# One decay scan per group with resets in the data, a first phase in half groups, and a new order of the early work

### Which function is being tuned?

```python
def _attn_ref(q, k, v, alpha):
    B, H, S, D = q.shape
    state = np.zeros((B, H, D, D), dtype=np.float32)
    y = np.zeros_like(q)
    for t in range(S):
        state = alpha[:, :, t, :, None] * state + np.einsum('bhd,bhe->bhde', k[:, :, t], v[:, :, t])
        y[:, :, t] = np.einsum('bhd,bhde->bhe', q[:, :, t], state)
    return y

def _moe_ref(x, w_in, w_out):        # d_model 384, d_ff 2048
    h = x @ w_in
    g = h * np.cos(h)
    return g @ w_out

def _moe2_ref(x, w1, w2, w3, w_out): # d_model 384, d_ff 768
    h = np.maximum(np.maximum(x @ w1, x @ w2), x @ w3)
    return h @ w_out
```

### Which lines change?

A group's alphas, of all four batches and both halves, become one row of 528 columns, in which a zero stands at the start of each half. One scan (multiply by alpha, add `starts`, which is one at these places and zero elsewhere) replaces eight scans of 63 or 64 columns, and gives the product that `half_mid` held. The clearing of k_split moves from DVE to POOL, ahead of POOL's first multiplications; POOL's masks and the clearing of the state move behind them. The keys of groups 0 and 1 are made, copied and waited for in halves of two batches. The early orders of DVE, ACT and POOL change: scans, reciprocals, masks of scores, rounding of weights and low parts of weights. In the first dense pass POOL's multiplications for groups 3 and 4 no longer stand back to back. In the second pass the copy that frees the accumulators of the first (`copy_half`) stands ahead of the `turn` of tile 2, and not behind its cosine.

```diff
 FILL = ((0, 0), (0, 1), (0, 2)), ((0, 3), (1, 0), (1, 1)), ((1, 2), (1, 3))
+RESETS = (0, HALF + 1)
+D_LO, D_HI = slice(0, HALF), slice(HALF + 2, CHUNK + 2)
+DW = CHUNK + 4
+RAWW = 2 * TOK + BATCH * DW
 QUAD = 32
...
 w_lo = sb("w_lo", [P, TILES1 * W1COLS], fp32r)
-raw = sb("raw", [P, 2, 3, BATCH, CHUNK])
+raw = sb("raw", [P, 2, RAWW])
+raw_qk = raw[:, :, 0:2 * TOK].rearrange("p s (c b n) -> p s c b n", c=2, b=BATCH)
+raw_alpha = raw[:, :, 2 * TOK:]
 v_all = sb("v_all", [P, 2, BATCH, 3, PAIR_E])
-decay = sb("decay", [P, 2, BATCH, CHUNK])
+decay = sb("decay", [P, 2, BATCH, DW])
 to_mid = sb("to_mid", [P, 2, BATCH])
-half_mid = sb("half_mid", [P, BATCH])
 from_mid = sb("from_mid", [P, 2, PAIRS, BATCH])
 k_dec = sb("k_dec", [P, 2, BATCH, CHUNK])
-ones = sb("ones", [P, HALF])
+ones = sb("ones", [P, 1])
+starts = sb("starts", [P, BATCH * DW])
 ident = sb("ident", [P, ROWS])
...
         wait(sp, "qk_done", g - 1)
-        wait(sp, "mid_done", g - 1)
+        wait(sp, "scan_done", g - 1)
         for hf, row in ((0, 0), (1, 64)):
...
 def _(pool):
-    nc.gpsimd.memset(raw[QUAD:64, 1, 0:2], 0.0)
-    nc.gpsimd.memset(raw[QUAD:64, 1, 2], 1.0).then_inc(S["pads_pool"], 1)
+    nc.gpsimd.memset(raw[QUAD:64, 1, 0:2 * TOK], 0.0)
+    nc.gpsimd.memset(raw_alpha[QUAD:64, 1], 1.0).then_inc(S["pads_pool"], 1)
     pool.wait_ge(S["init_dve"], 2)
...
                             base=0, pattern=[[-1, ROWS]], channel_multiplier=1).then_inc(S["init_pool"], 1)
-    pool.wait_ge(S["init_pool"], 1)
-    for h in range(2):
...
-    nc.gpsimd.memset(state[:], 0.0).then_inc(S["init_pool"], 1)
+    for rr, at in ((slice(0, 64), HALF), (slice(64, P), 0)):
+        pool.wait_ge(S["init_pool"], 1)
+        if at == 0:
+            pool.wait_ge(S["split_pads"], 1)
+        nc.gpsimd.memset(k_split[rr, :, :, :, at:at + HALF].rearrange("p s b h n -> p (s b) h n"),
+                         0.0).then_inc(S["split_pads"], 1)
+    pool.wait_ge(S["split_pads"], 2)
+    def masks():
+        pool.wait_ge(S["init_pool"], 1)
+        for h in range(2):
+            rr = slice(h * HALF, (h + 1) * HALF)
+            nc.gpsimd.affine_select(out=mask[rr, 0:HALF], in_=mask[rr, 0:HALF],
+                                    compare_op=ALU.is_ge, fill=0.0, base=0, pattern=[[-1, HALF]],
+                                    channel_multiplier=1).then_inc(S["init_pool"], 1)
+            pool.wait_ge(S["init_pool"], 2 * h + 2)
+            nc.gpsimd.affine_select(out=mask[rr, HIGH_AT], in_=mask[rr, HIGH_AT],
+                                    compare_op=ALU.is_ge, fill=0.0, base=0, pattern=[[1, HALF]],
+                                    channel_multiplier=-1).then_inc(S["init_pool"], 1)
+            pool.wait_ge(S["init_pool"], 2 * h + 3)
+        nc.gpsimd.memset(state[:], 0.0).then_inc(S["init_pool"], 1)
     lo, hi, R = slice(0, HALF), slice(HALF, CHUNK), slice(0, ROWS)
...
         s, g = p % 2, 4 * a + p
-        pool.wait_ge(S["scan_done"], BATCH * (g + 1))
+        pool.wait_ge(S["scan_done"], g + 1)
         wait(pool, "inc_done", BATCH * (g - 1))
-        mul(q_dec[R, s, :, hi], raw[R, s, 0, :, hi], decay[R, s, :, hi], ALU.mult)
-        return mul(k_dec[R, s, :, lo], raw[R, s, 1, :, lo], decay[R, s, :, lo], ALU.mult)
-    def mul_inverse(a, p):
+        mul(q_dec[R, s, :, hi], raw_qk[R, s, 0, :, hi], decay[R, s, :, D_HI], ALU.mult)
+        return mul(k_dec[R, s, :, lo], raw_qk[R, s, 1, :, lo], decay[R, s, :, D_LO], ALU.mult)
+    def mul_inverse(a, p, b=slice(0, BATCH), done="qk_done"):
         s, g = p % 2, 4 * a + p
-        pool.wait_ge(S["inv_done"], BATCH * (g + 1))
-        mul(q_dec[R, s, :, lo], raw[R, s, 0, :, lo], inv_decay[R, s, :, lo], ALU.mult)
-        mul(k_dec[R, s, :, hi], raw[R, s, 1, :, hi], inv_decay[R, s, :, hi], ALU.mult).then_inc(S["qk_done"], 1)
-    def decay_qk(a, p):
-        mul_decay(a, p)
-        mul_inverse(a, p)
+        pool.wait_ge(S["inv_done"], BATCH * g + b.stop)
+        mul(q_dec[R, s, b, lo], raw_qk[R, s, 0, b, lo], inv_decay[R, s, b, lo], ALU.mult)
+        mul(k_dec[R, s, b, hi], raw_qk[R, s, 1, b, hi], inv_decay[R, s, b, hi], ALU.mult).then_inc(S[done], 1)
     def low_weights(k):
...
     mul_decay(0, 0).then_inc(S["qk_pool"], 1)
+    masks()
     mul_decay(0, 1)
+    mul_inverse(0, 1, slice(0, 2), "qk_half1")
     low_weights(0)
-    mul_inverse(0, 1)
+    mul_inverse(0, 1, slice(2, BATCH))
     low_weights(1)
...
     low_weights(4)
-    low_weights(5)
+    mul_inverse(0, 2)
     for i in range(TILES1):
-        if i == 7:
-            decay_qk(0, 3)
-        if i == 12:
-            decay_qk(1, 0)
         g_low(i)
-        if i == 0:
-            mul_inverse(0, 2)
-        if i in (2, 3):
-            low_weights(4 + i)
+        if i in (0, 2, 3):
+            low_weights({0: 5, 2: 6, 3: 7}[i])
+        if i in (4, 9):
+            mul_decay(*{4: (0, 3), 9: (1, 0)}[i])
+        if i in (7, 12):
+            mul_inverse(*{7: (0, 3), 12: (1, 0)}[i])
     def step(c, s, attend, prepare_next, half):
...
     act.wait_ge(S["init_pool"], 1)
+    def copy_keys(s, b, done):
+        for rr, at in ((slice(0, 64), slice(0, HALF)), (slice(64, ROWS), slice(HALF, CHUNK))):
+            last = nc.scalar.activation(k_split[rr, s, b, :, at],
+                                        k_dec[rr, s, b].rearrange("d b (h n) -> d b h n", h=2), ACT.Copy)
+        last.then_inc(S[done], 1)
     def split_keys(a, p):
...
         wait(act, "s_done", BATCH * (g - 1))
-        for rr, at in ((slice(0, 64), slice(0, HALF)), (slice(64, ROWS), slice(HALF, CHUNK))):
-            last = nc.scalar.activation(k_split[rr, s, :, :, at],
-                                        k_dec[rr, s].rearrange("d b (h n) -> d b h n", h=2), ACT.Copy)
-        last.then_inc(S["split_done"], 1)
+        copy_keys(s, slice(0, BATCH), "split_done")
+    def split_first(p, part):
+        if part:
+            act.wait_ge(S["qk_done"], p + 1)
+            copy_keys(p, slice(2, BATCH), "split_done")
+        else:
+            act.wait_ge(S["qk_pool"], 1)
+            act.wait_ge(S[f"qk_half{p}"], 1)
+            copy_keys(p, slice(0, 2), "split_half")
     def turn(t, half):
...
         nc.scalar.activation(g_hi[:, odd, at], gated[:, cols], ACT.Copy).then_inc(S["ghi_done"], 1)
-    split_keys(0, 0)
-    act.wait_ge(S["init_pool"], 6)
+    split_first(0, 0)
+    split_first(0, 1)
     high_weights(0)
     high_weights(1)
+    act.wait_ge(S["init_pool"], 6)
     first_state(0)
+    first_state(1)
     high_weights(2)
-    split_keys(0, 1)
-    first_state(1)
+    split_first(1, 0)
+    x_high0(0)
     first_state(2)
+    split_first(1, 1)
     first_state(3)
-    x_high0(0)
+    first_state(4)
     high_weights(3)
-    first_state(4)
-    high_weights(4)
     first_state(5)
-    high_weights(5)
     first_state(6)
     x_high0(1)
+    high_weights(4)
     first_state(7)
+    high_weights(5)
     high_weights(6)
...
             g_high(i - 1, True)
+        if i in (2, 8, 14):
+            split_keys(*{2: (0, 2), 8: (0, 3), 14: (1, 0)}[i])
         cosines(i, True)
-        if i == 2:
-            split_keys(0, 2)
-        if i == 8:
-            split_keys(0, 3)
-        if i == 14:
-            split_keys(1, 0)
         if 7 + i < TILES1:
...
                     g_high(t - 1, half)
+            if half and i == 2:
+                act.wait_ge(S["acc_done"], TILES1)
+                low_ready(act, TILES1 - 1)
+                copy_half(0).then_inc(S["x2_half"], 1)
             turn(t, half)
...
                 split_high(0, 0, i - 4)
-            if half and i == 2:
-                act.wait_ge(S["acc_done"], TILES1)
-                low_ready(act, TILES1 - 1)
-                copy_half(0).then_inc(S["x2_half"], 1)
         if attend:
...
 def _(dve):
-    nc.vector.memset(raw[QUAD:64, 0, 2], 1.0).then_inc(S["pads_done"], 1)
-    nc.vector.memset(raw[QUAD:64, 0, 0:2], 0.0).then_inc(S["pads_done"], 1)
-    nc.vector.memset(decay[:, :, :, 0], 1.0)
+    nc.vector.memset(raw_alpha[QUAD:64, 0], 1.0).then_inc(S["pads_done"], 1)
+    nc.vector.memset(raw[QUAD:64, 0, 0:2 * TOK], 0.0).then_inc(S["pads_done"], 1)
     nc.vector.memset(ones[:], 1.0).then_inc(S["init_dve"], 1)
...
     nc.vector.memset(mask[:], 1.0).then_inc(S["init_dve"], 1)
-    for rr, at in ((slice(0, 64), HALF), (slice(64, P), 0)):
-        last = nc.vector.memset(k_split[rr, :, :, :, at:at + HALF].rearrange("p s b h n -> p (s b) h n"), 0.0)
-    last.then_inc(S["split_pads"], 1)
-    dve.wait_ge(S["init_dve"], 1)
+    nc.vector.memset(starts[:], 0.0).then_inc(S["starts_done"], 1)
+    dve.wait_ge(S["starts_done"], 1)
+    for at in RESETS:
+        nc.vector.memset(starts.rearrange("p (b n) -> p b n", n=DW)[:, :, at], 1.0).then_inc(S["starts_done"], 1)
+    dve.wait_ge(S["starts_done"], 3)
     R = slice(0, ROWS)
-    def scan(a, p, b):
+    def scan(a, p):
         s, g = p % 2, PAIRS * a + p
-        if b == 0:
-            if isinstance(a, int) and g == 0:
```

(118 more changed lines are left out.)

18 lines of the change are left out of this document (4 added, 14 removed).

### Where does the old version spend its time?

One profiled execution on the slowest core, in us unless ns is written; L12 is line 12 of the kernel. 1 busy time (PEld: TensorE's weight loads), 2 busy tenths in 40 slices (PEclk: granted clock), 3 DMA queues, 4 the chain that ended last, 5 costly groups with the idle time before them and its releaser, 6 DMA issues.

```text
span 866.2 us, 15682 instructions
## 1 busy us (share of the span) xinstructions
PE 830.0 (96%) x5446; PEld 758.2 (88%) x5446; DVE 606.4 (70%) x1270; ACT 428.8 (50%) x929; POOL 228.6 (26%) x258
## 2 busy tenths in 40 slices
PE   3688899999999999999999999999999999999998
PEld 3588899888888888888888878889999999999998
DVE  8689787777777777777776467757666566556454
ACT  3676777544444445444544356646344444334333
POOL 6565465333333332333333213210000000000000
PEclk9789999999999999999999999999999999999999
DMA  8633224222222213222213001120101010100001
GB/s 252 197 100 79 54 79 111 82 51 49 58 84 55 56 55 92 55 56 56 59 61 137 2 37 55 66 99 2 37 37 38 38 37 36 36 0 36 1 38 37
DMA packets 13780, 54.35 MB, mean 63 GB/s; under 512 B 1968, under 2 KB 2480, under 8 KB 13712
## 3 DMA queue, kind: packets, MB, share of 16 engines
q1 hardware_dynamic: 12992, 49.55, 19.7%
q0 software_dynamic: 720, 3.93, 1.1%
HBM read 44.04 MB, written 9.44 MB: 62 GB/s over the span
## 4 chain that ended last, share of the span: by engine, by line
PE 49%; DVE 1%; ACT 1%; issue 0%; POOL 0%; DVEq 0%; ACTq 0%
PE h_ps L1348 4%; PE score L1348 4%; PE h_ps L1350 4%; PE h_ps L1349 4%; PE score L1350 4%; PE score L1349 4%; PE h_ps L1244 2%; PE h_ps L1246 2%; PE h_ps L1245 2%; PE acc_pair L1244 2%; PE acc_pair L1246 2%; PE acc_pair L1245 2%; PE acc_pair L1329 1%; PE acc_pair L1330 1%; PE acc_pair L1328 1%; PE acc_last L1245 1%
## 5 line engine op out<-in xcount | busy, mean ns | idle before, releaser
L443 POOL TENSOR_TENSOR work<-work 128x512 f32<-128x512 f32 (+1 forms) x91 | 108.2, 1188 | 283.2 <-DVE work L961 259.3
L592 ACT ACTIVATE work<-work 128x512 f32<-128x512 f32 (+1 forms) x112 | 63.7, 569 | 143.1 <-POOL work L443 121.3
L1244 PE MATMUL h_ps<-x_hi,w_hi 128*128 128x512 f32 (+1 forms) x282 | 111.9, 397 | 2.2 <-DVE x_lo L891 1.1
L947 DVE TENSOR_TENSOR work<-work,h_ps 128x512 f32<-128x512 f32 (+1 forms) x94 | 58.6, 623 | 76.1 <-ACT work L592 75.7
L1246 PE MATMUL h_ps<-x_lo,w_hi 128*128 128x512 f32 (+1 forms) x282 | 104.8, 371 | 0.0
L1245 PE MATMUL h_ps<-x_hi,w_lo 128*128 128x512 f32 (+1 forms) x282 | 104.2, 370 | 0.0
L833 DVE RECIPROCAL inv_decay<-decay 112x128 f32<-112x128 f32 x96 | 90.3, 943 | 0.4
L599 ACT ACTIVATE g_hi<-work 128x512 fp32r<-128x512 f32 (+1 forms) x112 | 63.4, 566 | 44.4 <-DVE work L947 39.1
L1244 PE MATMUL acc_pair<-g_hi,w_hi 128*128 128x512 f32 (+1 forms) x224 | 82.7, 369 | 1.5 <-POOL g_lo L451 1.2
L1245 PE MATMUL acc_pair<-g_hi,w_lo 128*128 128x512 f32 (+1 forms) x224 | 81.6, 364 | 0.0
L1246 PE MATMUL acc_pair<-g_lo,w_hi 128*128 128x512 f32 (+1 forms) x224 | 81.5, 364 | 0.0
(11 more groups left out here) (225 smaller groups left out, 2447.0 us busy)
## 6 DMA issues: line engine op xcount, KB each, us to landing
v_all<-val SPq DMA_DIRECT2D x24, 576.0 KB, 3.7
raw<-qka SPq DMA_DIRECT2D x46, 288.0 KB, 4.7
block_out<-x SPq DMA_DIRECT2D x6, 768.0 KB, 5.9
x_in<-block_out SPq DMA_DIRECT2D x6, 768.0 KB, 4.3
raw<-wb SPq DMA_DIRECT2D x12, 384.0 KB, 3.0
out<-raw POOLq DMA_DIRECT2D x5, 768.0 KB, 3.5
stage_own<-wa SPq DMA_DIRECT2D x6, 384.0 KB, 7.6
x<-wa SPq DMA_DIRECT2D x6, 384.0 KB, 6.0
```

Source lines behind the costliest of these rows:

```text
L443: nc.gpsimd.tensor_tensor(frac[:, cols], turns[:, cols], whole[:, cols], ALU.subtract).then_inc(S["frac_done"], 1)
L592: nc.scalar.activation(cosine[:, cols], frac[:, cols], ACT.Sin, scale=-TURN if half and t < POOL_FRAC else TURN).then_inc(S["cos_done"], 1)
L947: nc.vector.tensor_tensor(gated[:, cols], cosine[:, cols], h, ALU.mult).then_inc(S["g_done"], 1)
L1244: mm(ps, w_hi[:, w_at], xh, start=first, stop=False, skip_group_check=shared)
```

### How fast was the old version?

| | before |
|---|---|
| time, median of 3 runs | 867.58 us (867.17 to 868.38) |
| profiled execution, its time | 867.87 us |
| its span | 866.2 us |
| PE busy | 830.0 us (96%) |
| DVE busy | 606.4 us (70%) |
| ACT busy | 428.8 us (50%) |
| POOL busy | 228.6 us (26%) |

### What was predicted before the run?

PE was taken to bound the kernel nearly everywhere behind the first 110 us. Terms of 3 + 2.5 + 0.5 + 1.5 + 1.5 = 9.0 us, all on PE's path, led to a forecast of 858.6 us, range 852 to 866 us.

### Did it help?

New time over old: 0.9911, so faster.

The changed kernel takes 859.68 us (859.01 to 861.18 in 4 runs), the kernel before 867.49 us beside it. The ratio is 0.9911, with an interval from 0.9894 to 0.9928. The prediction was 858.6 us. The profiled execution has a span of 857.6 us, 8.6 us less than before, and PE is busy for 825.7 us in place of 830.0.

The account below looks back on a forecast made before the run.

Parts of the forecast that it names:

- The start, 3 us: At the kernel's start, where PE waits 13.0 us for keys: PE's first matmul comes about 3 us earlier.
- Keys of group 1 and x_lo, 3 us: First phase: 2.5 us back from PE's other 6.0 us of key waits, 0.5 of the 2.8 us wait for x_lo.
- The copy of the accumulators, 1.5 of 2.7 us: First phase: the copy of the accumulators ahead of the turn takes back 1.5 of 2.7 us.
- POOL's multiplications apart, 1.5 us: First dense pass, 60 to 70 and 80 to 90 us: POOL's four multiplications apart cost perhaps 1.5 us less in all.
- The steady steps, nothing: Steady steps: PE bounds and DVE has slack, so nothing is counted for the single scan.
- way to a slower kernel: Steady steps: one long scan holds DVE, PE loses about 0.5 us at some 20 scans; 872 us, chance of slower 0.06.

### Why was the prediction right, and where its sum was off?

The time was forecast at 858.6 us and measured at 859.7, with a ratio to the kernel before of 0.9911 (0.9894 to 0.9928). The main cause of the gain is the first phase, in which PE's waits fell from 30.1 to 23.0 us in all, above all by 3.0 us at the first matmul, 2.1 at a rounding on DVE (x_lo) and 2.7 at a copy of accumulators. PE also runs less of this phase at the lower granted clock. The trace shows a lead of 10.1 us when the phase is over, of which 8.6 us are left at the end. That PE is bound elsewhere and the gain lies in its first waits was right. The single terms were right in part, and that the sum came so near is luck: errors of either sign cancelled, and some 2.5 us come from a cause that no term had.

- **The start, 3 us.** The forecast held that PE's first matmul would come 3 us earlier. It came at 10.05 us in place of 13.05. With the keys of group 0 whole again it came at 12.74 us and the kernel took 862.7 us; with the clearing of k_split back on DVE it came at 11.17 us and the kernel took 861.7 us. This term was sized right, and a later start shows at the end in full.
- **Keys of group 1 and x_lo, 3 us.** The size was right and the place was misread. At the first tile of the dense layer the lead had grown from 3.0 to 5.4 us. The forecast put 2.5 us of this down to keys of group 1, as the cause of 6.0 us of waiting. But the kernel before waited only 0.47 us for these; the rest of the 6.0 us were 3.1 us for group 2 and 2.3 us for group 3, later, in the dense pass. The 3.1 us are gone in the changed kernel, at the price of 1.5 us more for low parts from POOL, and the wait for group 3 is 2.9 us. The growth of the lead is mainly the wait for x_lo, with 2.1 us taken back and not 0.5: a scan of 63 columns that stood ahead of this rounding took 2.62 us beside POOL, and the diff puts that work behind it. With group 1 alone whole again in the new order the kernel took 866.8 us, 7.1 us more, since PE then waited 3.4 us for these keys and worked at a granted clock of 0.66 on average from 20 to 30 us, where it had 1.00. That is what the halves are worth in the new order and not what they won over the old one. The forecast read waits only and had no term for the clock. In the first 110 us the kernel before lacks 10.2 us of full granted clock and the changed one 3.4 us.
- **The copy of the accumulators, 1.5 of 2.7 us.** Too small. With this copy alone put back behind the cosine the kernel took 862.5 us, 2.9 us more. The wait of 2.7 us vanished whole.
- **POOL's multiplications apart, 1.5 us.** The size isn't settled, and the mechanism was misread. The forecast had PE wait for a low part behind these multiplications from 60 to 70 and from 80 to 90 us. In the kernel before it waited there 2.3 us for the keys of group 3 and 2.0 us for masked scores, and only 0.4 us for a low part. With the multiplications back together the kernel took 860.4 us, 0.7 us more, within the spread of the runs, and lost 1.2 us in the stretch around the second of them.
- **The steady steps, nothing.** Wrong. The scan of 1.25 us at the second tile of each step held up the rounding there, and PE waited 1.1 us for a state in each of four steps. With the scan moved by one tile, to where DVE sits idle for 2.8 us, the kernel took 855.7 us, 4.0 us less than the changed one. The forecast had this as its way to a slower kernel, with 0.5 us at each of some 20 scans; it happened at one scan in a step and not at all of them. The argument that DVE has slack failed, because its slack of a step didn't lie at that tile.
- **Addresses, which no term had.** The new and resized tiles move PE's operands by 2,100 bytes. The kernel before, with 2,100 unused bytes at this place and nothing else, took 865.2 us, against 867.5 to 868.1 for the kernel before in the sets of runs. So 2 to 3 of the 7.8 us are the move of the operands and not the schedule.

The new schedule with the operands back at the old offset modulo 64 bytes took 862.2 us, about 5.3 us under the 867.5; at the new addresses the two schedules took 859.7 and 865.2 us, 5.5 us apart. So of the gain of 7.8 us, about 5.3 us are the schedule's and 2.5 us the addresses'. The parts of the schedule don't add up: undone one at a time, the halves of group 0, those of group 1, the clearing of k_split, the copy's place and the parting of POOL's products cost 15.8 us in sum. Each puts one old piece into the new order and not the old kernel back, as group 1 shows; how much of the rest is overlap and how much the clock was not separated. The new order of DVE's early work, which the traces make the likely source of the 2.1 us at x_lo, was not put back alone.

### What carries over to other kernels?

Where the busiest engine starts late, hand it its first work in halves: with the keys of the first group whole again the kernel took 3.0 us more. Before a wait in a sum is put down to one cause, look up in the timeline where each of its parts lies: of 6.0 us that the forecast put down to one group of keys, that group had 0.5. Undoing one part of a change in the new kernel shows what the new kernel needs, and not what the old one lacked. A long instruction has to stand where its engine is idle in the timeline, not merely where the step has slack: one place or the next made 4.0 us. Beside work on POOL, one scan of 1.79 us cost DVE less than eight of 3.65 us together, and POOL paid the difference, which is a gain where DVE is the one waited for. And before a change of some tenths of a per cent is put down to its schedule, run the old kernel with the new addresses; unused columns in one tile made 2 to 3 us here.

### What did the runs show of the hardware?

**Addresses and the speed of matmuls.** With all of PE's activation operands at 36 modulo 64 bytes (an odd multiple of 4, counted up from the sizes of the tiles in the kernel), a matmul of 128x512 took 389 ns; at 40, 48 and 0 it took 395 ns. In the second layer it was the other way round: 290.5 to 290.9 us at 36, 287.3 to 288.0 us at the others, with 128x256 matmuls on x_hi and w_lo of 283 ns at 36 and 279 ns in the kernel before, at 48. The times of the last step (70.0 or 71.6 us) and of the second layer went with the offset in all 14 kernels, whatever their schedule, which fits a split between multiples of 8 bytes and the rest, though only one offset of the rest was tried. Why the two layers differ in sign, and which operand it is, stays open. A kernel with the first layer's operands at one offset and the second's at the other was not tried.

**DVE beside POOL.** A subtraction of POOL of 1.29 us took 2.17 us when it was issued beside a scan of DVE that had 1.09 us to go, and ended 1.08 us behind the scan's end. Most of it seems to wait for the scan, and not to run slower all along. In the kernel before, a scan of 63 columns took 2.62 us beside POOL, where the median of its kind is 0.28. Eight scans that take 1.60 us alone took 3.65 us beside POOL, and POOL's three subtractions 2.10 us; one scan of the same columns took 1.79 us and POOL's three 3.58 us. The Trainium skill says, in "SBUF — State Buffer" under "SBUF: two separate sides", that a DVE instruction with two inputs in SBUF and a GpSimd instruction that reads SBUF share a pair of ports by an exclusive lock, which whichever starts first holds for the whole instruction. The delays agree in kind; the 0.88 us are a little less than the 1.09 us that the scan still had to go.

**The price of a column of a scan.** The scan of 528 columns took 1.25 us, where a product of 512 columns on DVE took 0.69 us. The Trainium skill says, in "DVE: opcode table, instruction layouts, handler registers and perf-mode slots" under "Datapath and trigger behaviour", that the built-in scan runs at half throughput. The two durations agree, with 1.8 to 1. Putting eight scans into one saved only 0.34 us of 1.60 where POOL is idle.

**The clock of PE.** The granted clock was 0.5 of full speed (1.2 GHz) in stretches of the first phase, each behind a time in which PE had idled: before, 0.71 on average from 20 to 30 us, where PE was busy for 6.68 of 10 us, and 0.66 from 40 to 50 us, where it was busy for 6.88. The changed kernel had 1.00 from 20 to 30 us and from 40 to 50 us. So a wait in this phase costs its own length and then that of the slower work behind it. The granted clock doesn't tell all of it. The same pair of output matmuls, in the kernel before where the clock was 0.50, then in the changed kernel, twice where it was 1.00:

```profile
26.78 0.63 PE L1223 MATMUL y_ps<-scores,v_all 128*96 128x128 f32 x2
```

```profile
15.25 0.63 PE L1243 MATMUL y_ps<-scores,v_all 128*96 128x128 f32 x2
21.82 0.38 PE L1243 MATMUL y_ps<-scores,v_all 128*96 128x128 f32 x2
```

In its first 8 us of work the changed kernel ran at the slower of the two paces, though the profile shows 1.00 there; the kernel before did so for its first 4 us. The sums of 10.2 and 3.4 us leave this out.
